# Two row halves of the array for the low-weight term of the last 64 channels

**Profiler page.** One profiled execution on the slowest core, in us unless ns is written; L12 is line 12 of the kernel. 1 busy time (PEld: TensorE's weight loads), 2 busy tenths in 40 slices (PEclk: granted clock), 3 DMA queues, 4 the chain that ended last, 5 costly groups with the idle time before them and its releaser, 6 DMA issues.

```text
span 1225.8 us, 28260 instructions
## 1 busy us (share of the span) xinstructions
PE 1130.0 (92%) x8172; PEld 1073.5 (88%) x8173; DVE 764.4 (62%) x2242; ACT 565.5 (46%) x1556; POOL 468.1 (38%) x592
## 2 busy tenths in 40 slices
PE   5987787688999999999987999999999999999996
PEld 3865566578999999999987999999999999999996
DVE  6543346557777877777757565665656556565553
ACT  3532223322443433433434565655556556565553
POOL 1165445541212212222123454444445445454443
PEclk9987676689999999999999999999999999999998
DMA  5443314261223223123222313131312214111111
GB/s 174 142 139 107 99 48 128 78 199 49 63 64 96 61 62 97 52 70 96 57 62 93 109 45 104 45 112 52 108 46 68 81 45 114 46 45 49 49 55 37
DMA packets 63798, 99.44 MB, mean 81 GB/s; under 512 B 10147, under 2 KB 49786, under 8 KB 63632
## 3 DMA queue, kind: packets, MB, share of 16 engines
q1 hardware_dynamic: 42000, 48.28, 13.7%
q0 software_dynamic: 21760, 50.69, 13.5%
HBM read 64.47 MB, written 34.97 MB: 81 GB/s over the span
## 4 chain that ended last, share of the span: by engine, by line
PE 72%; DVE 12%; issue 7%; another core or an unknown queue 3%; ACT 2%; DVEq 2%; DMA 1%; SPq 1%; POOL 0%; POOLq 0%; ACTq 0%
PE ph L1115 30%; PE py L1126 19%; PE py L1131 9%; PE ph L1715 3%; PE ph L1716 2%; DVE h_lo L872 2%; DVE xrow L1578 1%; PE pt L1104 1%; DVE w1s L440 1%; PE py L1745 1%; DVE y_sum L932 1%; PE py L1744 1%; DVE xT_b L1604 1%; PE py L1743 1%
## 5 line engine op out<-in xcount | busy, mean ns | idle before, releaser
L1126 PE MATMUL py<-w2s,h_hi 128*128 128x384 f32 x1472 | 446.5, 367 | 3.1 <-issue 3.0
L1115 PE MATMUL ph<-xa_hi,w1s 128*128 128x256 f32 x1472 | 388.3, 285 | 6.8 <-issue 6.5
L628 ACT ACTIVATE h_hi<-ph 128x512 fp32r<-128x512 f32 x368 | 217.8, 592 | 328.5 <-PE ph L1115 307.1
L1131 PE MATMUL py<-w2s,h_lo 128*128 128x192 f32 x1472 | 349.2, 257 | 7.3 <-DVE h_lo L872 5.3
L872 DVE SCALAR_TENSOR_TENSOR h_lo<-ph,h_hi 128x512 fp32r<-128x512 f32 x368 | 249.4, 689 | 139.1 <-ACT h_hi L628 119.5
L1115 PE MATMUL ph<-xb,w1s 128*128 128x256 f32 x1472 | 294.7, 281 | 0.0
L1131 PEld LDWEIGHTS py<-w2s,h_lo 128*128 128x128 f32 x1472 | 281.6, 193 | 8.2 <-issue 7.2
L1115 PEld LDWEIGHTS ph<-xa_hi,w1s 128*128 128x128 f32 x1472 | 279.4, 190 | 8.3 <-issue 8.2
L1126 PEld LDWEIGHTS py<-w2s,h_hi 128*128 128x128 f32 x1472 | 273.8, 191 | 6.2 <-issue 6.0
L1115 PEld LDWEIGHTS ph<-xb,w1s 128*128 128x128 f32 x1472 | 227.1, 190 | 0.0
L1115 PE MATMUL ph<-xa_lo,w1s 128*128 128x256 f32 x736 | 207.0, 281 | 0.0
(11 more groups left out here) (264 smaller groups left out, 1616.5 us busy)
## 6 DMA issues: line engine op xcount, KB each, us to landing
xg<-bucket_rows POOLq DMA_DIRECT2D x89, 202.0 KB, 2.7
w2raw<-in_moe_w SPq DMA_DIRECT2D x16, 768.0 KB
w1raw<-in_moe_w SPq DMA_DIRECT2D x16, 512.0 KB
w1raw<-in_moe_w SPq DMA_DIRECT2D x32, 256.0 KB
work<-in_x SPq DMA_DIRECT2D x4, 1440.0 KB
work<-in_x SPq DMA_DIRECT2D x4, 1344.0 KB
bucket_rows<-fill SPq DMA_DIRECT2D x24, 202.0 KB
xg_rest<-bucket_rows POOLq DMA_DIRECT2D x58, 64.0 KB, 2.6
```

What stands on the lines that cost most here:

```text
L628: act.activation(h_hi[:, 2 * q:2 * q + 2, :], ph[q][:, :].rearrange("p (c t) -> p c t", c=2), ACT.Relu).then_inc(layers[l]["h_high"], 1)
L1115: ins = pe.matmul(to, w, v[:, :], start=n == 0, stop=n == len(parts) - 1)
L1126: return pe.matmul(py[s][:, 0:2 * D], h_hi[:, f, t], w2s[:, slot, f, :, :].rearrange("p c d -> p (c d)"), start=f == 0, stop=f == FC - 1)
L1131: return pe.matmul(py[s][:, 0:D], h_lo[:, f, t], w2s[:, slot, f, 0, :], start=False, stop=False)
```

**Timings so far.**

| | before |
|---|---|
| time, median of 3 | 1155.2 us |
| span of the profiled execution | 1225.8 us |
| TensorE matmul busy | 1130.0 us (92%), 8172 instructions |
| VectorE busy | 764.4 us (62%) |
| ScalarE busy | 565.5 us (46%) |
| first product, matmuls with `xa_hi` / `xb` / `xa_lo` | x1472 / x1472 / x736 |
| second product, matmuls with `h_hi` / `h_lo` | x1472 / x1472 |

**Computes.**

```python
def _moe2_ref(x, expert_emb, tau, w1, w2) -> np.ndarray:
    ...
    out = np.zeros((N, D), dtype=np.float32)
    for e in range(E):
        mask = expert_idx == e
        if not mask.any():
            continue
        h = np.maximum(x[mask] @ w1[e], 0.0)
        out[mask] = gate_w[mask, None] * (h @ w2[e])
    return out.astype(np.float32)
```

**Change tried.** The fifth matmul of a chunk (low part of the weights, last 64 channels) had 128 rows: low weights on both halves, with the high part of x on one half and the low part on the other. Now it has 64 rows, low weights with the high part of x alone; the product of the two low parts is no longer added. One chunk takes the upper half of the rows and a chunk of the next bank the lower half, for which the high part of x is copied to both halves (`x_rest`). These matmuls come first, and then the other four of every chunk, first for the even chunks of all four banks and then for the odd ones. `hidden` is raised when the odd chunk of a bank is done. Registers read from tables are also clamped (`reg_alu`).

```diff
-        xb = sb("xb", [P, TILE], fp32r)
+        x_rest = sb("x_rest", [P, 4, P], fp32r)
+        xb = x_rest[:, 1:1 + SUB, :]
...
             act.activation(xa_hi[:, :], pt[:, 0:TILE], ACT.Copy)
             if side_by_side:
 
-                act.activation(xb[0:DR, 0:P], pt[0:DR, TILE:TILE + P], ACT.Copy)
-                act.activation(xb[DR:P, P:TILE], pt[DR:P, TILE:TILE + P], ACT.Copy).then_inc(layers[l]["x_high"], 1)
+                act.activation(x_rest[0:DR, 1, :], pt[0:DR, TILE:TILE + P], ACT.Copy)
+                act.activation(x_rest[DR:P, 2, :], pt[DR:P, TILE:TILE + P], ACT.Copy)
+                act.activation(x_rest[DR:P, 0, :], pt[0:DR, TILE:TILE + P], ACT.Copy)
+                act.activation(x_rest[0:DR, 3, :], pt[DR:P, TILE:TILE + P], ACT.Copy).then_inc(layers[l]["x_high"], 1)
                 return
-            act.activation(xb[0:DR, :], pt[0:DR, TILE:2 * TILE], ACT.Copy).then_inc(layers[l]["x_high"], 1)
+            rest = pt[0:DR, TILE:2 * TILE].rearrange("p (s t) -> p s t", s=SUB)
+            act.activation(xb[0:DR, :, :], rest, ACT.Copy)
+            act.activation(x_rest[DR:P, 0::3, :], rest, ACT.Copy).then_inc(layers[l]["x_high"], 1)
...
             dve.tensor_tensor(xa_lo[:, :], pt[:, 0:TILE], xa_hi[:, :].bitcast(fp32), ALU.subtract)
             if side_by_side:
-                dve.tensor_tensor(xb[DR:P, 0:P], pt[0:DR, TILE:TILE + P], xb[0:DR, 0:P].bitcast(fp32), ALU.subtract)
-                dve.tensor_tensor(xb[0:DR, P:TILE], pt[DR:P, TILE:TILE + P], xb[DR:P, P:TILE].bitcast(fp32),
+                dve.tensor_tensor(x_rest[DR:P, 1, :], pt[0:DR, TILE:TILE + P], x_rest[0:DR, 1, :].bitcast(fp32),
+                                  ALU.subtract)
+                dve.tensor_tensor(x_rest[0:DR, 2, :], pt[DR:P, TILE:TILE + P], x_rest[DR:P, 2, :].bitcast(fp32),
                                   ALU.subtract).then_inc(layers[l]["x_low"], 1)
                 return
-            dve.tensor_tensor(xb[DR:P, :], pt[0:DR, TILE:2 * TILE], xb[0:DR, :].bitcast(fp32),
-                              ALU.subtract).then_inc(layers[l]["x_low"], 1)
+            dve.tensor_tensor(xb[DR:P, :, :], pt[0:DR, TILE:2 * TILE].rearrange("p (s t) -> p s t", s=SUB),
+                              xb[0:DR, :, :].bitcast(fp32), ALU.subtract).then_inc(layers[l]["x_low"], 1)
...
-        def first_product(pe, l, slot, q):
+        def low_rest(pe, slot, c, side_by_side):
+
+            upper = x_rest[0:DR, 1::2, :] if side_by_side else x_rest[0:DR, 1:3, :]
+            lower = x_rest[DR:P, 0:3:2, :] if side_by_side else x_rest[DR:P, 0::3, :]
+            for q in range(0, FC // 2, 2):
+                for rows_of, x, b in ((slice(0, DR), upper, q), (slice(DR, P), lower, q + 1)):
+                    f = slice((2 * b + c) * P, (2 * b + c + 1) * P)
+                    pe.matmul(ph[b][:, c * TILE:(c + 1) * TILE], w1s[rows_of, slot, 1, 1, f], x,
+                              start=True, stop=False)
+
+        def first_product(pe, l, slot, side_by_side=False, behind=lambda q: None):
             for c in range(2):
-                f = slice((2 * q + c) * P, (2 * q + c + 1) * P)
-                to = ph[q][:, c * TILE:(c + 1) * TILE]
-                parts = ((w1s[:, slot, 0, 0, f], xa_hi), (w1s[:, slot, 0, 0, f], xa_lo),
-                         (w1s[:, slot, 1, 0, f], xa_hi), (w1s[:, slot, 0, 1, f], xb),
-                         (w1s[:, slot, 1, 1, f], xb))
-                for n, (w, v) in enumerate(parts):
-                    ins = pe.matmul(to, w, v[:, :], start=n == 0, stop=n == len(parts) - 1)
-            ins.then_inc(layers[l]["hidden"], 1)
+                low_rest(pe, slot, c, side_by_side)
+                for q in range(FC // 2):
+                    f = slice((2 * q + c) * P, (2 * q + c + 1) * P)
+                    to = ph[q][:, c * TILE:(c + 1) * TILE]
+                    parts = ((w1s[:, slot, 0, 0, f], xa_hi[:, :]), (w1s[:, slot, 0, 0, f], xa_lo[:, :]),
+                             (w1s[:, slot, 1, 0, f], xa_hi[:, :]), (w1s[:, slot, 0, 1, f], xb))
+                    for n, (w, v) in enumerate(parts):
+                        ins = pe.matmul(to, w, v, start=False, stop=n == len(parts) - 1)
+                    if c == 1:
+                        ins.then_inc(layers[l]["hidden"], 1)
+                        behind(q)
...
+                pe.reg_load(ready_read, info[0:1, 0, bass.ds(j, 1)])
+                pe.reg_alu(ready_of, ready_read, 1, ALU.max)
...
             def tile(j, par, slot, ready, x, load, behind):
-                for q in range(FC // 2):
-                    first_product(pe, 0, slot, q)
+                def finished(q):
                     if q == 2:
-
                         pe.wait_ge(L["tile_out"], j)
                         pe.wait_ge(L["placed"], j - 1)
                         y_transposed(pe, 1 - par)
+
+                first_product(pe, 0, slot, behind=finished)
...
             def tile(i, u, slot, ready):
                 j = i * 2 + (EARLY + u)
-                for q in range(FC // 2):
-                    first_product(pe, 1, slot, q)
+                first_product(pe, 1, slot, side_by_side=True)
                 transposed_beside(pe, 1 - u, (L[f"loaded{1 - u}"], (i + (1 + u)) * LOAD))
                 pe.wait_ge(L["tile_out"], j)
                 pe.wait_ge(w_ready, ready)
```

More of the change, by code:

```diff
@@ L1171, in first_layer_pe @@
             slot_of = pe.alloc_register("slot_of_0")
+            ready_read = pe.alloc_register("ready_read_0")
             def look_ahead(j):
-                pe.reg_load(ready_of, info[0:1, 0, bass.ds(j, 1)])
+                pe.reg_load(ready_read, info[0:1, 0, bass.ds(j, 1)])
+                pe.reg_alu(ready_of, ready_read, 1, ALU.max)
                 pe.reg_load(slot_of, info[0:1, 2, bass.ds(j, 1)])
             def tile(j, par, slot, ready, x, load, behind):
-                for q in range(FC // 2):
-                    first_product(pe, 0, slot, q)
+                def finished(q):
                     if q == 2:
@@ L1196, in first_layer_pe @@
             pairs_of = [pe.alloc_register(f"pairs_of_0_{k}") for k in range(3)]
+            pairs_read = pe.alloc_register("pairs_read_0")
             def tables(q):
@@ L1202, in tables, with last_places @@
                 else:
-                    pe.reg_load(pairs_of[q - 1], n_half[0][0:1, q - 1:q])
+                    pe.reg_load(pairs_read, n_half[0][0:1, q - 1:q])
+                    pe.reg_alu(pairs_of[q - 1], pairs_read, 0, ALU.max)
             pe.wait_ge(L["x_low"], 1)
-            for q in range(FC // 2):
-                first_product(pe, 0, 0, q)
+            def last_places(q):
                 if q == 2:
                     positions(NG - 1)
+            first_product(pe, 0, 0, behind=last_places)
             transposed(pe, 0, xg[:, 1], (a_load[1], 16))
@@ L1265, in second_layer_pe, with last_finished @@
             pe.sem_inc(L["turn"], 1)
-            for q in range(FC // 2):
-                first_product(pe, 1, 0, q)
+            def last_finished(q):
                 if q == 1:
@@ L1275, in second_layer_pe @@
                         y_transposed(pe, 1)
+            first_product(pe, 1, 0, behind=last_finished)
             transposed(pe, 1, x_early[1], early_tile(1).load)
@@ L1290, in second_layer_pe @@
             pairs_of = [pe.alloc_register(f"pairs_of_{k}") for k in range(3)]
+            pairs_read = pe.alloc_register("pairs_read_1")
+            ready_read = pe.alloc_register("ready_read_1")
             def look_ahead(j):
-                pe.reg_load(ready_of, info[0:1, 0, bass.ds(j, 1)])
+                pe.reg_load(ready_read, info[0:1, 0, bass.ds(j, 1)])
+                pe.reg_alu(ready_of, ready_read, 1, ALU.max)
                 pe.reg_load(slot_of, info[0:1, 2, bass.ds(j, 1)])
@@ L1297, in second_layer_pe @@
                 pe.wait_ge(L["x_low"], t)
-                for q in range(FC // 2):
-                    first_product(pe, 1, 0, q)
+                first_product(pe, 1, 0)
                 if t + 1 < EARLY:
@@ L1310, in second_layer_pe @@
                     if t + 1 == EARLY and q >= 1:
-                        pe.reg_load(pairs_of[q - 1], n_half[1][0:1, q - 1:q])
+                        pe.reg_load(pairs_read, n_half[1][0:1, q - 1:q])
+                        pe.reg_alu(pairs_of[q - 1], pairs_read, 0, ALU.max)
             skip = pe.snap(pairs_of[0], min_val=0, max_val=NPAIRS)
```

**Predicted.** TensorE bounds the kernel before from 800 us on; afterwards the ScalarE and VectorE loop sets the second-layer tile. About 35 us there and 22 us in the first layer make 57 us slower: 1212 us, range 1175 to 1248.

**Outcome.** The kernel now needs 6.9% more time.

| | before | after |
|---|---|---|
| time, median | 1156.6 us (1154.95 to 1158.64, 4 runs) | 1237.5 us (1235.43 to 1239.9, 4 runs) |
| ratio, 95% interval | | 1.0687 [1.0658, 1.0716] |

The change costs 81 us. The profiled execution of the kernel after has a span of 1236.2 us, as long as its timed runs. The first profile of the kernel before (1225.8 us) was not typical: its first product began at 225.6 us, at a granted clock of 0.79 from 100 to 340 us. A second profile, of the kernel before with the clamps of the change (1157.1 us in its timed runs, so the same), has a span of 1155.1 us and begins its first product at about 173 us. I compare with that second profile from here on.

What follows compares the result with a forecast made beforehand.

Steps and rivals of the forecast that it cites:

- The main cause: Second layer: first hidden bank finishes later, so the ScalarE and VectorE loop sets a 10.2 us tile; 35 us over 59 tiles.
- The copies on ScalarE as a part of that loop: Serial loop of a tile: two more ScalarE copies of 0.27 us each add about 0.5 us.
- The mis-sized term: First hidden bank of a tile: finished only after 24 units instead of 10 matmuls, 1.64 us later.
- TensorE's gain of 43 us: First product: eight half-array matmuls cost as much as four, saving 0.47 us a tile over 92 tiles, less changing cost.
- My strongest way to the other side: Whole kernel: serial work shorter without profile, halves overlap fully, TensorE still sets the tile; about 1120 us; chance of faster 0.10.
- The first layer, estimated at 22 us: First layer: scores of y wait longer for the low part of y, 0.6 to 0.8 us on 33 tiles.
- That the serial work might be shorter without a profile: ScalarE and VectorE work after the first bank: shorter in unprofiled execution, one condition for about 1120 us.

**Why the prediction was right, and which term was too small.**

I forecast 1212 us (1175 to 1248); 1237.5 us were measured, 81 us slower where I had 57.

- The main cause, that the new order delays the first hidden bank and so lengthens a loop over ScalarE and VectorE until it, and not TensorE, sets the tile: right, and shown. In the kernel before, the next tile's x was ready 1.69 us ahead of TensorE's need; after, TensorE starts 0.16 us behind it, and a second-layer tile takes 10.63 us in place of 9.62. Putting the order back bank by bank, with the half arrays and the copies kept, took the kernel from 1237.5 to 1178.6 us, so 59 of the 81 us hang on the order. With whole-array matmuls and no copies, delaying the first bank by 5 matmuls cost the second layer nothing, by 15 cost 11 us, by 18 cost 31 us, as a loop with slack would.
- Built up step by step, the 81 us are: 46 us for the new order with the fifth matmuls brought forward as whole-array ones (1203.1 us), 14 more for the half array in their place (1217.0 us), 20 more for the ScalarE copies of x (1237.5 us).
- The copies on ScalarE as a part of that loop: I had said 0.5 us a tile. With TensorE's work as it is and the copies left out the kernel took 1217.0 us, 20 us less, so TensorE alone does not set its tile; the second layer fell by 21.1 us, 0.36 us a tile.
- The mis-sized term: "1.64 us later" for the first bank. ScalarE began on it 3.73 us behind the tile's start, where it had begun 1.61 us behind: 2.12 us later. I had counted four half-array matmuls as two whole ones, 0.23 us, and said that I had no row for changing the array. Four take 0.43 us, the first whole matmul behind them another 0.11 us, and the change from whole to half about 0.09 us (0.21 us from the last whole matmul's start at 1002.35 to the half-array one at 1002.56, in place of 0.12). Two such groups stand ahead of the first bank, the first one's way in ahead of the tile's start: 0.20 + 0.11 and 0.09 + 0.20 + 0.11, or 0.71 us more in all, of which 0.48 us shows in that tile and all of it against the next tile of the kernel before, where ScalarE had begun 1.38 us behind the start. From x being ready to TensorE's start I had 0.1 us, and it is 0.16. That made the tile 10.63 us, not 10.2, and the second layer 62 us longer, not 35.
- TensorE's gain of 43 us, if the two row halves run at the same time and changing costs nothing: the halves do overlap (eight of them took 0.66 us alternating between row halves, 1.14 us on one half), but a group of four with its changes costs 0.63 us where four whole matmuls cost 0.47. So there was no gain even for TensorE alone; with the order put back and two such groups a tile, the kernel was 22 us slower than before. My strongest way to the other side, 1120 us with TensorE still setting the tile, was therefore not open: with the order put back and all eight in one group, the kernel took 1149.5 us.
- The first layer, estimated at 22 us because TensorE's scores of y would wait longer for VectorE's low part of y: 16 us. That wait grew as said, from 4.6 us (8 times) to 12.1 us (30 times) between 173 and 580 us, so 7.5 of the 16 us are idle time there. That layer has its own limits: with the fifth matmul of every chunk left out it gained 8 us where TensorE's work fell by 31 us.
- That the serial work might be shorter without a profile: the kernel after has the same time in both (1236.2 and 1237.5 us).

What stays open: how the 16 us of the first layer divide between the wait for y, TensorE's longer first product and the expert weights; with the order put back and two groups of half-array matmuls it was +5.0 us, in the order of the change with whole-array matmuls +15.0 us, and no run takes the wait for y away.

**What to carry to other kernels.**

When work is reordered on the busiest engine, ask when its first result leaves, not only when its last one does. Draw the loop from one tile's start over the other engines to the next tile's start and compare it with the tile: here 7.9 of 9.6 us, so 1.7 us of delay were free (1.5 us if TensorE's 0.16 us to start behind x is counted), and the change spent 2.5 us (2.12 on the first bank and 0.42 on copies). Use row halves in long groups: with this cost of changing, a group of four 256-column matmuls lost 0.16 us and one of eight won 0.07 us, and one group a tile, bank by bank, made the kernel 0.7% faster than before (interval of the ratio 0.9905 to 0.9955). Raise the semaphore of a step before work that its waiter does not need; here `x_high` stands behind the copies, and no run tried it ahead of them.

**What the runs showed of the hardware.**

- Two 64-row fp32r matmuls of 256 columns on different row halves, written to different PSUM banks, run at the same time: 0.058 us each against 0.117 us on one half.
- Changing between whole and half array costs about 0.40 us for a group, of four matmuls and of eight alike: 0.09 us into it (read at a group of four), 0.20 us fixed in it, 0.11 us more for the first whole matmul behind it. With a tile that TensorE sets, one group of eight made it 9.55 us and two of four 9.94 us, in place of 9.62. The Trainium skill, "TensorEngine Tiling (Array Packing)", section "Key Properties", says that changing the tiling mode drains TensorE and that tiles run in parallel. The traces agree that two row halves run in parallel (0.058 us against 0.117) and that a change costs time (0.40 us); that it is a drain no run shows.
- The parts do not add up: the order with whole arrays costs 46 us and the half arrays with their copies, without the order, 22 us, together 68, but both at once 81. What is free as long as TensorE sets the tile (the copies, in the kernel of 1149.5 us) costs nearly its full length once the loop does (0.36 us a tile of 0.42 us of copies).
